# The first sequence's transform and the warming products, issued as four column strips of 32

**Trace summary.** The page is one execution under the profiler, slowest core; times in us unless marked ns, Lnnn a source line. Parts: engine busy times, 40 slices in busy tenths (PEclk is TensorE's granted clock), DMA queues, the critical chain, the costliest instruction groups (busy, mean ns, idle before and its releaser), DMA issues.

```text
span 591.4 us, 10584 instructions
## 1 busy us (share of the span) xinstructions
PE 577.7 (98%) x3564; PEld 536.3 (91%) x3564; DVE 449.3 (76%) x1140; ACT 319.7 (54%) x771; POOL 94.5 (16%) x99
## 2 busy tenths in 40 slices
PE   8999999999999999999999999999998999999996
PEld 5978888888888899999999999999998999999996
DVE  4689888877776688887998777678886677776672
ACT  2674646554546565555556454656557455565450
POOL 0710302020202010211022020102201111011111
PEclk9999999999999999999999999999999999999999
DMA  8429956241510005211011010016104954355000
GB/s 311 162 65 196 386 191 202 94 153 54 189 53 24 2 11 190 104 39 37 29 36 34 2 32 0 4 31 227 49 2 156 360 175 133 126 189 198 28 28 28
DMA packets 42365, 64.03 MB, mean 108 GB/s; under 512 B 4518, under 2 KB 31991, under 8 KB 42300
## 3 DMA queue, kind: packets, MB, share of 16 engines
q1 hardware_dynamic: 38556, 56.72, 29.6%
q0 software_dynamic: 3744, 6.52, 3.1%
HBM read 40.74 MB, written 26.63 MB: 114 GB/s over the span
## 4 chain that ended last, share of the span: by engine, by line
PE 89%; DVE 5%; issue 2%; SPq 1%; ACT 1%; DMA 1%; POOLq 0%; DVEq 0%; ACTq 0%
PE bank L305 69%; PE bank L1420 4%; PE bank L1460 3%; PE bank L1363 3%; PE bank L1375 2%; PE bank L1348 2%; DMA first_partner<-in_x 1%; PE bank L1651 1%; PE bank L1432 1%; DVE xt L999 0%; PE bank L1473 0%; SPq L528 0%; DVE square L1150 0%; PE bank L1660 0%; PE bank L1661 0%
## 5 line engine op out<-in xcount | busy, mean ns | idle before, releaser
L305 PE MATMUL bank<-k,wv 128*128 128x384 f32 (+1 forms) x768 | 159.0, 357 | 0.0
L305 PEld LDWEIGHTS bank<-k,wv 128*128 128x128 f32 x768 | 137.1, 188 | 11.2
L305 PE MATMUL bank<-xk,wk 128*128 128x384 f32 (+1 forms) x564 | 119.6, 357 | 0.0
L687 POOL DMA_INDIRECT dispatched<-rows,slot x54 | 57.7, 1069 | 351.0 <-DVE slot L1121 339.4
L305 PEld LDWEIGHTS bank<-xk,wk 128*128 128x128 f32 x564 | 100.1, 188 | 7.5
L818 ACT ACTIVATE relu<-bank 128x384 f32<-128x384 f32 (+1 forms) x130 | 68.6, 530 | 69.0 <-PE bank L305 52.5
L1150 DVE TENSOR_TENSOR square<-relu 128x384 f32<-128x384 f32 (+1 forms) x129 | 78.2, 608 | 28.2 <-ACT relu L818 23.6
L813 ACT ACTIVATE k<-square 128x384 fp32r<-128x384 f32 (+1 forms) x129 | 72.2, 560 | 17.0 <-DVE square L1150 16.8
L1145 DVE TENSOR_TENSOR k<-square,k 128x384 fp32r<-128x384 f32 (+1 forms) x128 | 77.2, 603 | 3.4 <-ACT k L813 3.4
L305 PE MATMUL bank<-down_w,he 128*128 128x256 f32 x576 | 72.0, 284 | 0.0
L305 PEld LDWEIGHTS bank<-down_w,he 128*128 128x128 f32 x576 | 70.4, 191 | 0.0
(11 more groups left out here) (151 smaller groups left out, 770.5 us busy)
## 6 DMA issues: line engine op xcount, KB each, us to landing
out_rows<-blank SPq DMA_DIRECT2D x16, 768.0 KB, 4.6
raw_up<-in_moe_w SPq DMA_DIRECT2D x8, 1024.0 KB, 5.4
raw_down<-in_moe_w SPq DMA_DIRECT2D x8, 1024.0 KB, 9.4
got<-dispatched SPq DMA_DIRECT2D x18, 409.5 KB, 3.1
x_area<-in_x SPq DMA_DIRECT2D x12, 384.0 KB, 5.9
y<-in_x SPq DMA_DIRECT2D x9, 384.0 KB, 6.6
dispatched<-blank SPq DMA_DIRECT2D x1, 3276.0 KB, 20.6
first_partner<-in_x SPq DMA_DIRECT2D x3, 384.0 KB, 6.0
```

The source lines that it names most:

```text
L305: done = nc.tensor.matmul(bank, w, x, start=first and i == 0, stop=last and i == len(terms) - 1)
L687: nc.gpsimd.indirect_dma_start(out=slots_dram, out_offset=bass.IndirectOffsetOnAxis(ap=slot[:, g:g + 1], axis=0), in_=rows[:, g, :], in_of ...
```

**Starting point.**

| | us |
|---|---|
| median of 3 runs (592.6 to 593.97) | 593.54 |
| time of the profiled execution | 593.21 |
| its span | 591.4 |
| TensorE matmul busy | 577.7 (98%) |
| VectorE busy | 449.3 (76%) |
| ScalarE busy | 319.7 (54%) |

**Reference program.**

```python
# x: (4, 3072, 256)
X = np.fft.fft(x, axis=1)
X = np.fft.fft(X, axis=2)
x = X.real.astype(np.float32)
# mixture with the previous token, then two gated products
xk = mu_k * x + (1 - mu_k) * x_prev
xr = mu_r * x + (1 - mu_r) * x_prev
k = np.maximum(xk @ w_k, 0.0)                  # (256 -> 1024)
v = k * k @ w_v                                # (1024 -> 256)
x = (1 / (1 + np.exp(-(xr @ w_r)))) * v
# then a top-1 mixture of 8 experts with a capacity, over all 12288 tokens
```

**Modification.** A product of the first sequence's transform is no longer one matmul with up to 128 stationary columns, but one matmul for each strip of 32 stationary columns, written to the 32 partitions of the bank that belong to the strip. The moving operand is the same for all strips of a product. The warming products on relu are issued in the same manner, but for the last, narrower one. The transforms of the other three sequences keep the full width (`by=full_width`).

```diff
+STRIP = 32
@@ tensor block
+                def across(bank, stationary, moving):
+                    width = stationary.shape[-1]
+                    for lo in range(0, width, STRIP):
+                        strip = slice(lo, min(lo + STRIP, width))
+                        done = mm(bank[strip], stationary[:, strip], moving, start=True, stop=True)
+                    return done
+
+                def full_width(bank, stationary, moving):
+                    return mm(bank, stationary, moving, start=True, stop=True)
+
                 def keep_warm(count):
-                    keep_warm_with(count, relu[:, 0, 0:P], relu[:, 1, :])
+                    for _ in range(count):
+                        across(lb, relu[:, 0, 0:P], relu[:, 1, :])
 
-                def step1(seq, pairs, c):
+                def step1(seq, pairs, c, by=full_width):
...
-                            done = mm(bank[:, at:at + 2 * JOWN], x_own[:, a, i * P:(i + 1) * P], c_first[:, residue, :], start=True, stop=True)
+                            done = by(bank[:, at:at + 2 * JOWN], x_own[:, a, i * P:(i + 1) * P], c_first[:, residue, :])
...
-                def step2(seq, pairs, i):
+                def step2(seq, pairs, i, by=full_width):
...
-                            done = mm(bank[:, (q - lo) * ZO:(q - lo + 1) * ZO], y[:, o, q, :], c_second[:, cols], start=True, stop=True)
+                            done = by(bank[:, (q - lo) * ZO:(q - lo + 1) * ZO], y[:, o, q, :], c_second[:, cols])
...
-                def step3(seq, quads, g):
+                def step3(seq, quads, g, by=full_width):
...
-                            done = mm(bank[:, at:at + SCOLS], z[:, q, lo:lo + P], m, start=True, stop=True)
+                            done = by(bank[:, at:at + SCOLS], z[:, q, lo:lo + P], m)
@@ first_dft
-                        step1(0, first_pairs, c)
+                        step1(0, first_pairs, c, across)
...
-                        step2(0, first_pairs, i)
+                        step2(0, first_pairs, i, across)
...
-                        step3(0, first_quads, g)
+                        step3(0, first_quads, g, across)
```

**Estimate beforehand.** The prediction took input, then TensorE, as the bound; +10.5 us for steps 2 and 3, +9 us up to the end of step 1 and about 1 us for later warming products made +20 us: 613 us, range 593 to 652.

**Effect.** Change in run time: +0.63%.

| | before | after |
|---|---|---|
| median of 6 runs, us | 593.23 (592.6 to 593.97) | 596.93 (595.62 to 599.04) |
| profiled execution, us | 593.21 | 597.34 |
| its span, us | 591.4 | 595.5 |
| instructions | 10584 | 11592 |

The ratio of the times is 1.0063, with a 95% interval of 1.0042 to 1.0083: the change costs about 3.7 us.

What follows compares the result with a forecast made beforehand.

Steps and rivals of the forecast that it cites:

- TensorE is the bound behind 14.3 us, and a delay of the stage is hardly won back: First sequence's transform: input binds up to 14.3 us, then TensorE, 99% busy after this stage, so delay there mostly stays.
- A product in four strips runs at half the pace, about 0.43 us: Second and third steps of the first transform: 432 ns a product against 229, adding 10.5 us over 52 products.
- The price of 54 ns a record: Taken from a narrow product, 0.54 us for ten records; eight records for a product in strips then cost 432 ns.
- The second reason: In-order issue on TensorE: only the next strip's first record runs beside a strip's second, so a product takes 460 ns.
- the strongest way to no loss: All four strips run fully side by side, records queueing per strip: a product stays near 215 to 229 ns, kernel 593 us.
- no overlap at all: Case where strips do not overlap: the three steps and the warming products cost about 60 us more.
- The warming products double, so that step 1 starts near 11 us: Before step 1: a warming product goes from about 0.85 to 1.7 us; the first four end near 11, not 7.8 us.
- 593 us if the strips run fully side by side: Kernel time forecast for full overlap of the four strips, with a product staying near 215 to 229 ns.

**Why the prediction was right in direction and wrong in size.**

**Main cause.** The change makes the kernel 3.7 us slower because its 1008 added instructions outrun TensorE's instruction supply. The program comes over a DMA queue in 16 KB blocks of about 256 instructions. With strips of 32 TensorE uses a block up in about 3.6 us, and a block took 3.8 us to come even on idle DMA engines, counted from when the one before came into use; behind the input traffic it took 6.8 us (16.32 to 23.14). So TensorE stood still for 0.88 us in step 1 and 2.19 us in step 2. With strips in steps 2 and 3 alone the kernel took 596.16 us and the stop moved to record 155 of step 2, 219 records from the start against 221, just where the block ends; with the later weight loads held back, so that less traffic lay ahead of the block, it shrank from 2.19 to 0.82 us, a new one of 1.72 us came a block later, and the kernel took 595.98 us; with strips of 64 one stop of 0.22 us was left and the kernel took 593.17 us, no measurable loss. The Trainium skill, "Runtime: NRT & Kernel Launch", section "Instruction fetch mechanics", gives blocks of 16 KiB (256 instructions), and the trace agrees (252 instructions to a packet); it calls the cost of crossing into a block mostly hidden, and here it is not: 0.7 to 2.2 us each with strips of 32 under traffic.

**A second part is a clock at half.** In the changed kernel's profiled execution the granted clock was 0.5 from 24.2 to 27.6 us, after the 2.19 us of idleness, and the second half of step 2 took 4.73 us where the first, with as many records, took 3.07 us: 1.66 us more. It is no necessary part. With the later weight loads held back the clock stayed at 1.0, and 3.3 us were lost all the same. The fastest execution of the changed kernel, 595.62 us, had a mean clock of 0.999, which leaves no room for 3.4 us at half (0.003 of the mean), and it is still 2.4 us over the median before. What dropped the clock where it fell stays open: with a stop of 1.78 us put into the full-width kernel it stayed at 1.0.

The account to the opening of the dense layers, in the two profiled executions, before against after: step 2 began 1.00 us later (0.88 us of it the first stop); step 2 took 4.01 us more (2.19 the stop, 1.66 the clock, 0.16 the pace); step 3 took 0.82 us less. Together 4.2 us, the delay of the opening; the span grew by 4.1 us. Step 2 of the profiled execution before began early, at 16.88 us, where four other runs with a full-width step 1 began it at 17.18 to 17.25, so about 0.3 us of the first term is scatter.

**"TensorE is the bound behind 14.3 us, and a delay of the stage is hardly won back": held.** 4.2 us at the opening became 4.1 us at the end, in the two profiled executions.

**"A product in four strips runs at half the pace, about 0.43 us": this is the step that failed.** It carried 19 of the 20 us. A product took 0.236 us in step 2 (0.229 at full width) and 0.216 us in step 3 (3.46 / 16, against 3.73 / 16 = 0.233). The price of 54 ns a record came from the ten records of five narrow products, which all wrote the same 24 partitions of the bank; records on different strips followed each other every 3.07 / 104 = 0.030 us. The second reason, that records issued in order can overlap only from one strip to the next, would have given the same half pace and is refuted by the same rows: all four strips overlapped, both records of each. Full overlap had been named as the strongest way to no loss, and a time within 0.2% of the old one was given a chance of 0.16. For no overlap at all the forecast said about 60 us more; its own terms give more, 76 products at 3 x 0.229 us and six warming products at 3 x 0.85 us, 67 us before the last three.

**"The warming products double, so that step 1 starts near 11 us": failed with it.** The four took 6.18 us instead of 5.83, and step 1 began at 8.00 us instead of 7.66. Even that is within the scatter of full-width runs, whose four took 5.83 to 6.69 us.

**"593 us if the strips run fully side by side": failed too.** They do, and it is still 3.7 us more. The 593 us lay at the lower end of the stated range, so the measured 596.93 us fell inside it, but not by the forecast's terms. The forecast counted eight loads and eight records for a product as time in the array, never as instructions that have to be brought in. The sum had no term for that; the direction came out right by luck, by another mechanism than the one forecast.

**Why a faster step 3 gives nothing.** With strips in step 3 alone that step took 5.88 us instead of 6.52 us, and the kernel 593.51 us against 592.72 us, no measurable difference. The first mixing subtraction on VectorE, which follows on the chain, took 1.21 us instead of 0.61 us while GpSimd was still splitting a weight; that this held it up is likely and not shown. Another 0.3 us is a step 2 that began later in this execution than in the one before.

**What to carry to other kernels.**

Before a change multiplies instructions, compare two times: how long the engine takes for the 256 instructions of a block, and how long a block takes to come. An "issue" gap in the middle of a run of equal products, one block's count of instructions away from the next gap, is the sign that blocks come too late. Look at the DMA traffic around the gap as well, since a block queues behind bulk loads, and shifting a load shifts the wait to another block. Take the price of instructions that may overlap from rows that use different parts of the array, not the same one.

**What the runs showed of the hardware.**

- Strips of 32 columns with four-byte data overlap fully: eight matmul records for one product in 0.236 us, with 129 moving columns. The Trainium skill, "TensorE: Matmul & The Clock Gate", section "Part 3: Packing small matmuls — row/col tiling", gives a measured speedup of 2.38 times for three column tiles of 32. By that figure three tiles would take 3 / 2.38 = 1.26 times the time of one, an estimate from that page. Here four strips together took 1.03 times the time of the one full-width product (0.236 / 0.229), so the overlap was more complete than the page's figure.
- TensorE went on 2.3 to 2.4 us after the beginning of an instruction packet, at the end of each of the gaps (13.9 to 16.32 and 20.7 to 23.14 us in the changed kernel; 13.6 to 16.05, 19.05 to 21.49 and 24.5 to 26.90 us with the loads held back; 20.9 to 23.23 and 24.65 to 27.05 us with strips in steps 2 and 3 alone; 21.0 to 23.27 us with strips of 64). Traffic lengthened what lies ahead of the packet: with idle DMA engines it began 1.1 to 1.4 us after the block before came into use, with loads in flight 3.0 to 4.4 us after. That a block is asked for when the one before comes into use is inferred from these times, not shown by a record.
- Idle stretches of TensorE of 1.72 and 1.78 us in step 2 or 3, and of 1.36 to 1.70 us at the first expert, left the granted clock at 1.0; 1.96 and 2.19 us were followed by a granted clock of 0.5 for 3.4 us. These are single executions.
